# One unit of weights a step in block 0, folds first in step 7, and unit 3 inside the first attention pairs

### What does this kernel compute?

```python
def _attn_ref(q, k, v, w_phi):          # 8 x 8 heads, 576 x 64
    def phi(x):
        proj = np.einsum('bhsd,df->bhsf', x, w_phi)
        proj = proj - np.max(np.abs(proj), axis=-1, keepdims=True)
        return np.concatenate([np.exp(proj), np.exp(-proj)], axis=-1)
    q_p, k_p = (phi(q), phi(k))
    kv = np.einsum('bhsf,bhsd->bhfd', k_p, v)
    z = np.sum(k_p, axis=2)
    num = np.einsum('bhsf,bhfd->bhsd', q_p, kv)
    den = np.einsum('bhsf,bhf->bhs', q_p, z)[..., None] + 1e-06
    return num / den

def _moe_ref(x, w1, w2, w3, w_out):     # x: 4608 x 512, FF = 1024
    return ((x @ w1) * (x @ w2) @ w3) @ w_out

def _moe2_ref(x, w_gate, w1, w2):       # 8 experts
    logits = x @ w_gate
    expert_idx = np.argmax(logits, axis=1)
    ...
    for e in range(E):
        mask = expert_idx == e
        out[mask] = gate_w[mask, None] * (np.maximum(x[mask] @ w1[e], 0.0) @ w2[e])
```

### Which lines change?

- Unit 3 leaves the loop over w3 x w_out: its sums and high parts stand at the end of the first attention pair, its low parts on GpSimd in pairs two and three.
- In block 0 units 4, 5, 6, 7 take their sums and high parts in steps 2 to 5, and their low parts one step later, three ahead of the folds and four behind. The load of unit 5 stands behind that of unit 4.
- VectorE, not GpSimd, multiplies and combines the x of block 1, in steps 2 to 6 of block 0.
- In later turns no low part of the next x stands ahead of step 7's folds; low parts, gates, places and slots are interleaved after the last product, the logits are spread otherwise, and TensorE waits for the slots ahead of P2 of the next block and not at the end of the turn. In the last turn `places` on TensorE stands behind the `x2_product`.

```diff
-LOGITS_AT = (4, 4, 5, 5, 5, 5, 4, 0)
-LAST_LOGITS_AT = (4, 4, 8, 8, 8, 0, 0, 0)
+LOGITS_AT = (3, 4, 5, 6, 6, 5, 3, 0)
+LAST_LOGITS_AT = (5, 5, 8, 8, 6, 0, 0, 0)
-UNIT_AT = {2: 5, 3: 4, 5: 6, 6: 7}
-SUMS_AT = {1: 5, 2: 4, 4: 6, 5: 7}
-RANK = (0, 1, 2, 3, 5, 4, 6, 7)
+UNIT_AT = {2: 4, 3: 5, 4: 6, 5: 7}
+LOWS_AT = {3: 4, 4: 5, 5: 6, 6: 7}
@@ GpSimd, step of stage 1, and ahead of the pairs
+                if before(b, c, 1) and not before(b, c, 3):
+                    unit_low(pool, m, AHEAD - 1, range(4) if not before(b, c, 2) else range(4, NP))
-            for j in range(AHEAD):
+            for j in range(AHEAD - 1):
                 unit_low(pool, m, j)
@@ ScalarE and VectorE, loop over w3 x w_out
-                if j in (1, 2, 4, 5):
-                    unit_high(act, m, (1, 2, 4, 5).index(j))
+                if j in (1, 2, 4):
+                    unit_high(act, m, (1, 2, 4).index(j))
...
@@ their step of stage 1, at its end
+                if not before(b, c, 1):
+                    unit_high(act, m, AHEAD - 1)
...
+                else:
+                    unit_sums(dve, m, AHEAD - 1)
@@ DMA queue, first_turn
-                load_unit(sp, m, t, 5)
                 sp.wait_ge(x_lo, NP)
                 load_x(sp, m, 1)
                 load_rec(sp, m, 1, 0, rin[:, 0], r_in[0])
                 load_rec(sp, m, 1, 1, rin[:, 1], r_in[1])
                 sp.wait_ge(p_mm[3], 1)
                 load_unit(sp, m, t, 4)
+                load_unit(sp, m, t, 5)
@@ GpSimd, stage 2
             pool.sem_inc(lists_free, 1)
-            x_prepared(1)
             with pool.Fori(1, NB - 1) as i:
@@ ScalarE, turn
-                        if j == 2:
+                        act.wait_ge(p_mm[3], {2: 1, 3: 1, 4: 3, 5: 4}[j])
+                        if j == 3:
                             act.wait_ge(m["num_done"], 4 * PAIRS)
-                        else:
-                            act.wait_ge(p_mm[3], {3: 1, 5: 3, 6: 4}[j])
-                        if j == 6:
+                        if j == 5:
                             stored(act, m, 3)
                         unit_high(act, m, UNIT_AT[j])
@@ VectorE, turn
+            def first_x(j):
+                if 2 <= j < 6:
+                    c = j - 2
+                    dve.wait_ge(x_in, 192 + 64)
+                    dve.wait_ge(r_in[c % 2], 32 * (c // 2) + 32)
+                    dve.tensor_tensor(raw[c], raw[c], rin[:, c % 2].rearrange("p (t n) -> p t n", t=2), ALU.mult
+                                      ).then_inc(x_norm, 1)
+                if j == 6:
+                    dve.wait_ge(x_norm, 2 * DC)
+                    combine_t3(dve, m, xst)
+                    combine_t1(dve, m, xst, 1)
+                    combine_t2(dve, m, xst, 1)
+                    combine_t4(dve, m, xst, 1)
+
             def turn(i, more):
                 for j in range(FC):
                     if j >= 1:
                         product_t1(i, j - 1)
-                    if j == 7 and more:
-                        x_lows(i + 1, B11, T1)
+                    if not has_before(i) and j in LOWS_AT:
+                        unit_low(dve, m, LOWS_AT[j], range(3))
                     if has_before(i) or j > 0:
                         sum_c11(dve, m, i, j)
                         sums_c12_c22(dve, m, i, j)
+                    if not has_before(i) and j in LOWS_AT:
+                        unit_low(dve, m, LOWS_AT[j], range(3, NP))
+                    if not has_before(i) and j in UNIT_AT:
+                        unit_sums(dve, m, UNIT_AT[j])
                     if j >= 1:
                         low(i, j - 1)
                     product_t2(i, j)
                     if not has_before(i):
-                        if j in UNIT_AT:
-                            unit_low(dve, m, UNIT_AT[j])
-                        if j in SUMS_AT:
-                            unit_sums(dve, m, SUMS_AT[j])
-                        if j == 3:
+                        if j == 1:
                             inverse(dve, m, B - 1, m["eps_added"])
+                        first_x(j)
                         continue
...
-                    if j == (7 if more else 5):
+                    if j == 5 and not more:
                         gates(i - 1)
...
                 product_t1(i, FC - 1)
                 if more:
-                    x_lows(i + 1, T2)
+                    x_lows(i + 1, B11, T1)
                 low(i, FC - 1)
+                if has_before(i) and more:
+                    gates(i - 1)
                 if more:
-                    x_lows(i + 1, B21, B22, T3, T4)
+                    x_lows(i + 1, T2, B21)
                 if has_before(i) and more:
                     places(i - 1)
                     slots(i - 1)
+                if more:
+                    x_lows(i + 1, B22, T3, T4)
@@ TensorE, turn
                             products_p1_p5(nc, pe, m, i, j)
+                            pe.wait_ge(slots_done, i)
                             product_p2(nc, pe, m, i, j)
...
-                    if j == 5 and not more:
-                        places(i - 1)
                     if LAG <= j < FC - 1:
                         x2_product(i, j - LAG, range(BQ))
+                    if j == 5 and not more:
+                        places(i - 1)
...
-                if has_before(i) and more:
-                    pe.wait_ge(slots_done, i)
```

More of the change, by code:

```diff
@@ L251, in set_ready @@
         else:
-            pe.wait_ge(m["wc_lo"], NP * RANK[j] + NP)
+            pe.wait_ge(m["wc_lo"], NP * j + NP)
     elif j not in RESIDENT:
@@ L277, in store_unit @@
 def store_unit(sp, m, j):
-    sp.wait_ge(m["wc_lo"], NP * RANK[j] + NP)
+    sp.wait_ge(m["wc_lo"], NP * j + NP)
     slot = STAGED[j] if j < AHEAD else SLOT_OF[j]
@@ L296, in unit_sums @@
     dve.tensor_tensor(raw[S3], raw[A11], raw[S3], ALU.subtract).then_inc(m["wc_sum"], 1)
-    dve.wait_ge(m["wc_sum"], 4 * RANK[j] + 1)
+    dve.wait_ge(m["wc_sum"], 4 * j + 1)
     dve.tensor_tensor(raw[S2], raw[S1], raw[A11], ALU.subtract).then_inc(m["wc_sum"], 1)
-    dve.wait_ge(m["wc_sum"], 4 * RANK[j] + 3)
+    dve.wait_ge(m["wc_sum"], 4 * j + 3)
     dve.tensor_tensor(raw[S4], raw[A12], raw[S2], ALU.subtract).then_inc(m["wc_sum"], 1)
@@ L308, in unit_high, with unit_low @@
         if k >= S3:
-            act.wait_ge(m["wc_sum"], 4 * RANK[j] + {S3: 2, S1: 2, S2: 3, S4: 4}[k])
+            act.wait_ge(m["wc_sum"], 4 * j + {S3: 2, S1: 2, S2: 3, S4: 4}[k])
         act.copy(split[:, 0, k], plain[:, k]).then_inc(m["wc_hi"], 1)
-def unit_low(eng, m, j):
+def unit_low(eng, m, j, parts_of=range(NP)):
     split, plain = unit_slot(m, j)
-    eng.wait_ge(m["wc_sum"], 4 * RANK[j] + 4)
-    for k in range(NP):
-        eng.wait_ge(m["wc_hi"], NP * RANK[j] + k + 1)
+    eng.wait_ge(m["wc_sum"], 4 * j + 4)
+    for k in parts_of:
+        eng.wait_ge(m["wc_hi"], NP * j + k + 1)
         eng.tensor_tensor(split[:, 1, k], plain[:, k], split[:, 0, k].bitcast(F32), ALU.subtract).then_inc(m["wc_lo"], 1)
@@ L621, in step @@
                     return
+                if c == 3:
+                    store_unit(sp, m, 3)
                 if c == 2:
@@ L680, in _ @@
             store_unit(sp, m, 2)
-            store_unit(sp, m, 3)
             pairs(sp, step)
@@ L893, in _ @@
                 w34_low(j)
-                if j in (1, 2, 4, 5):
-                    unit_sums(dve, m, (1, 2, 4, 5).index(j))
+                if j in (1, 2, 4):
+                    unit_sums(dve, m, (1, 2, 4).index(j))
             def maxima(b, c, g):
@@ L1290, in first_turn @@
                 sp.wait_ge(p_mm[3], 3)
-                sp.wait_ge(m["wc_hi"], NP * RANK[4] + 1)
-                sp.wait_ge(m["wc_sum"], 4 * RANK[4] + 1)
+                sp.wait_ge(m["wc_hi"], NP * 4 + 1)
+                sp.wait_ge(m["wc_sum"], 4 * 4 + 1)
                 load_unit(sp, m, t, 6)
                 sp.wait_ge(p_mm[3], 4)
+                sp.wait_ge(m["wc_hi"], NP * 5 + 1)
+                sp.wait_ge(m["wc_sum"], 4 * 5 + 1)
                 stored(sp, m, 3)
@@ L1416, in scatter_ids @@
             def scatter_ids(i):
-                pool.wait_ge(slots_done, i + 1)
+                pool.wait_ge(slots_done, i + 2)
                 pool.sem_inc(places_seen, 1)
@@ L1761, in _ @@
             dve.sem_inc(lg_done, 2)
+            dve.sem_inc(slots_done, 1)
             count = [0]
@@ L2035, in _ @@
             dve.tensor_tensor(first_of, rq[:, 4], col, ALU.subtract).then_inc(slots_done, 1)
-            dve.wait_ge(slots_done, NB)
+            dve.wait_ge(slots_done, NB + 1)
             dve.wait_ge(lines_set, 1)
@@ L2173, in ids_by_place @@
             def ids_by_place():
-                pe.wait_ge(slots_done, NB)
+                pe.wait_ge(slots_done, NB + 1)
                 pe.wait_ge(idr_in, 16)
@@ L2220, in turn @@
                         if j == 6 and not more:
-                            pe.wait_ge(slots_done, i)
+                            pe.wait_ge(slots_done, i + 1)
```

(4 more changed lines are left out.)

### What does the profiler show before the change?

One profiled execution on the slowest core, in us unless ns is written; L12 is line 12 of the kernel. 1 busy time (PEld: TensorE's weight loads), 2 busy tenths in 40 slices (PEclk: granted clock), 3 DMA queues, 4 the chain that ended last, 5 costly groups with the idle time before them and its releaser, 6 DMA issues. The chain is left out here.

```text
span 1477.5 us, 34106 instructions
## 1 busy us (share of the span) xinstructions
PE 1439.1 (97%) x9252; PEld 1306.9 (88%) x9253; DVE 1126.3 (76%) x2343; ACT 768.1 (52%) x1812; POOL 565.5 (38%) x714
## 2 busy tenths in 40 slices
PE   9899999999997999999999999999999999999998
PEld 8899999999996899898998989888788878888887
DVE  6588888888866787888878787885877777777553
ACT  5587888788852323233232223324476666665542
POOL 6657666769832021212312122313233333323332
PEclk9999999999998999999999999999999999999999
DMA  7684444453736859797888979685577767775432
GB/s 261 241 169 105 108 102 113 116 151 101 248 98 232 292 177 221 228 233 205 247 175 257 182 220 223 196 240 134 174 225 243 238 214 239 241 224 184 152 129 73
DMA packets 137903, 281.24 MB, mean 190 GB/s; under 512 B 59136, under 2 KB 88576, under 8 KB 133618
## 3 DMA queue, kind: packets, MB, share of 16 engines
q1 hardware_dynamic: 130258, 260.31, 62.7%
q0 software_dynamic: 7584, 20.17, 4.1%
HBM read 217.24 MB, written 64.23 MB: 191 GB/s over the span
## 5 line engine op out<-in xcount | busy, mean ns | idle before, releaser
L199 PE MATMUL bank<-big,xs 128*128 (+1 forms) x2100 | 482.0, 391 | 4.1 <-DVE xs L1934 1.5
L199 PEld LDWEIGHTS bank<-big,xs 128*128 128x128 f32 x2100 | 393.9, 188 | 88.5 <-issue 5.5
L199 PEld LDWEIGHTS bank<-xs,big 128*128 128x128 f32 x3024 | 373.4, 193 | 30.5 <-DVE big L319 11.8
L199 PE MATMUL bank<-xs,big 128*128 128x256 f32 x3024 | 377.9, 285 | 21.3 <-DVE big L319 10.6
L199 PE MATMUL bank<-big 128*128 128x512 f32 (+1 forms) x1632 | 336.0, 349 | 0.0
L199 PEld LDWEIGHTS bank<-big 128*128 128x128 f32 (+1 forms) x1632 | 252.2, 165 | 30.8
L985 PE MATMUL bank<-bigf 128*128 128x66 f32 (+1 forms) x1152 | 150.7, 272 | 4.1 <-ACT bigf L770 4.1
L1408 POOL TENSOR_TENSOR arena<-arena,rin 128x512 f32<-128x512 f32 x32 | 46.1, 1450 | 276.0 <-DMA rin<-rec_scratch 203.2
L985 PEld LDWEIGHTS bank<-bigf 128*128 128x128 f32 x1152 | 144.8, 194 | 5.1 <-issue 4.4
L388 ACT COPY evict<-bank 128x256 f32<-128x256 f32 x72 | 26.9, 373 | 233.5 <-PE bank L199 233.5
L770 ACT ACTIVATE bigf<-arena 128x256 f32<-128x256 f32 (+1 forms) x320 | 110.3, 399 | 52.2 <-DVE arena L913 46.0
(11 more groups left out here) (227 smaller groups left out, 1831.5 us busy)
## 6 DMA issues: line engine op xcount, KB each, us to landing
big<-w_scratch SPq DMA_DIRECT2D x51, 1792.0 KB, 11.0
arena<-we SPq DMA_DIRECT2D x32, 1024.0 KB, 5.9
arena<-h_scratch SPq DMA_DIRECT2D x148, 128.0 KB
kqraw<-kq SPq DMA_DIRECT2D x32, 576.0 KB, 3.9
h_scratch<-xsf SPq DMA_DIRECT2D x36, 512.0 KB
w_scratch<-big SPq DMA_DIRECT2D x7, 1792.0 KB, 7.6
xT_scratch<-arena SPq DMA_DIRECT2D x32, 288.0 KB
rows_scratch<-arena SPq DMA_DIRECT2D x36, 256.0 KB
```

The source lines that it names most:

```text
L199: ins = nc.tensor.matmul(out, left[a], right[b], start=first and n == 0, stop=last and n == 2, **more)
```

### How long did it take before?

| | |
|---|---|
| median of 3 runs | 1480.09 us (1478.67 to 1480.89) |
| the profiled execution, its span | 1479.28 us, 1477.5 us |
| busy: PE, DVE, ACT, POOL | 97%, 76%, 52%, 38% |
| mean granted TensorE clock | 0.991 |

### What did the forecast say?

TensorE, busy for 97% of the span, was taken to bound the kernel. Removed waits of 3.8 + 13.2 + 7.5 = 24.5 us, less 3 given back, net 21 to 22, took 1480.1 to about 1458 us, range 1451 to 1468.

### What happened to the run time?

Run time went down by 1.1%.

| | before | after |
|---|---|---|
| median | 1479.38 us (1478.0 to 1480.89, 4 runs) | 1462.58 us (1459.42 to 1466.08, 4 runs) |
| ratio, 95% interval | | 0.9887 [0.9862, 0.9912] |
| span of the profiled execution | 1477.5 us | 1460.7 us |
| busy: PE, DVE, ACT, POOL | 97%, 76%, 52%, 38% | 98%, 77%, 52%, 38% |
| mean granted clock | 0.991 | 0.996 |

What follows compares the result with a forecast made beforehand.

Steps and rivals of the forecast that it cites:

- the waits that were priced: TensorE's waits at the three places touched (first pair's exponentials, block 0's low parts, step 7's folds), 23.1 us in sum.
- The turns: Step 7 of seven turns: P4 waits 8.7 us for the folds; moving low parts behind them removes about 7.5 us.
- Block 0: Units' low parts: 10.6 us of TensorE waits and 2.6 us of slow clock both go, 13.2 us removed.
- The give-back of block 0: Unit 4's late load holds up an eviction, 1.5 to 3 us; combining next x on VectorE may cost another 1.
- The opening: First attention pair: exponentials wait behind unit 3 on ScalarE and VectorE; moving unit 3 behind them removes all 3.8 us.
- TensorE would wait for the slots: End of each turn, before P2: strongest way to be slower, 4 us in each of seven turns, 1486 us; slower chance 0.03.

### Why was the prediction right in sum and off in its parts?

The forecast was 1458 us (1451 to 1468): 1480.1 less 24.5 us of removed waits, with 3 us given back. 1462.6 us was measured, 16.8 us gained (13 to 20 by the interval of the ratio, 0.9887 [0.9862, 0.9912]). TensorE does bound the kernel, and the waits that were priced did go. The main cause is block 0: with GpSimd's work on the next x out of VectorE's way it became about 9 us shorter. The turns, whose folds no longer wait, gave 7 to 9 us.

Ten kernels were traced, and most share a stretch's code with the kernel before or with the changed one. So each stretch can be compared over several executions (us, means in brackets; the first number is that of the kernel itself; executions with a late store in the opening or with stalls in the later blocks are left out there):

| stretch | code as before | code as changed | forecast, gain | gain by the means |
|---|---|---|---|---|
| start to block 0 | 419.70, 418.65 (419.2) | 416.65, 419.82, 420.37, 422.82, 418.66, 422.12, 415.95 (419.5) | 3.8 | -0.3 |
| block 0 | 79.54, 77.82, 78.75 (78.7) | 72.49, 68.45, 69.48, 68.67, 68.54 (69.5) | about 10 | 9.2 |
| blocks 1 to 7 | 452.84, 455.72, 456.23, 456.66 (455.4) | 446.31, 446.93 (446.6) | 7.5 | 8.7 |

**Block 0, the main cause.** The forecast said that GpSimd's work on the next x slows VectorE's low parts, that a gap of 8.3 us and 2.6 us of half clock come of it, and that about 10 us net would be gained. With the x of block 1 moved to VectorE and nothing else, seven low parts took 2.43 us in place of 6.68, the gap shrank from 8.32 to 1.63 us, and block 0 from 79.54 to 70.31 us. In the kernel before GpSimd was busy for 5.15 of the 6.7 us of these low parts, with the DMA idle; in the other it did nothing. That is the mechanism, shown alone in block 0; the run as a whole took 1532.0 us, for stalls in later blocks that the change does not have. That the units are spread over the steps is not seen to add to it: 68.45 to 72.49 us with it, 70.31 without. The Trainium skill, page "SBUF — State Buffer", section "Who interferes with whom", says that an operation of VectorE with both inputs in SBUF contends with GpSimd's reads for a shared port pair, and that the second to start is held up; the trace agrees, with the 6.68 and 2.43 us, though it does not show the port.

**The give-back of block 0.** The forecast put 1.5 to 3 us on unit 4's late load, which would hold up an eviction, and 1 us on combining x. The place was right, and so as a rule was the size: with this block 0 TensorE waited 2.0, 2.0, 2.2 and 3.0 us for ScalarE's evictions in four kernels. In the changed kernel's own trace it was 4.5: the load landed at 438.9 us, P6 waited 2.89 us, the same happened once more with unit 6 (1.64 us), and the clock fell to 0.68 of full from 440 to 444 us. So its 72.49 us is the longest of the five. Asking for unit 4 first left one wait of 1.3 us, and a block 0 of 67.55 us. Combining x shows no cost: TensorE waits for nothing in that step.

**The opening, the step that failed.** The forecast counted all 3.8 us as gone, in the words "It moves behind them, and I count all 3.8 as gone". With unit 3 moved alone the kernel took 1478.16 us, a ratio of 0.9995 [0.9985, 1.0005]: nothing. The wait went, with the half clock behind it, but the store of unit 3 moved as well, into the fourth pair, and the next k and q came late behind it: 3.2 us of wait near 108 us, and reduced clock after it. With the store in pair 22 the same move took 1472.83 us, 6.7 us less by the ratio (0.9955 [0.9940, 0.9969]). The forecast looked at the waits at the old place of the work and not at what its transfers meet at the new one.

**The turns.** The forecast took 7.5 us off the waits for folds in step 7. They fell from 8.7 to 0.8 us, and blocks 1 to 7 from 452.84 to 446.31 us. Without the turns' part the ratio is 0.9935, with it 0.9887. Some 5 us more were there to be had: TensorE waited 3.4 us for weights, and in one block ran 1.5 us longer at half clock after such a wait. The cause is the order on VectorE after the last product. Three low parts of the next x stand behind places and slots, so x is asked for 0.1 to 0.3 us ahead of the block's mark, where the kernel before asked 3.1 to 4.7 us ahead. The weights for step 4 are asked for 5.8 us after the mark and are needed 24.2 us after it. In blocks 2 to 7 of the changed kernel they landed after 23.3 to 26.1 us, past 24.2 in just the three blocks that waited. With x asked for 2.2 to 2.5 us ahead of the mark they landed after 18.7 to 21.5 us, no such wait was left, and blocks 1 to 7 took 440.57 us. Moving the gates' store behind unit 3's load, with x still late, left 5.0 us of such waits. The forecast had feared this stretch for another reason, that TensorE would wait for the slots; no such wait is in the trace.

**The sum.** The forecast's net gain was 21 to 22 us; less the 3.8 us of the opening it is 17 to 18, and 16.8 was measured. Of the changed kernel's one trace the parts are 3.05 + 7.05 + 6.53 + 0.17 = 16.8, but the opening's 3.05 was luck of that execution (seven executions with this opening began block 0 between 415.95 and 422.82 us), and so was the long block 0. The range held because the step that failed was small next to block 0 and the turns, which came out near their sizes.

### What carries over to other kernels?

When work moves to another place, follow its loads and stores too: here a store of 1.8 MB took back all that moving its unit had gained, and an x asked for some 3 us later brought 3.4 us of new waits and a stretch at half clock. Where an engine that is off the critical path shares the time with the one on it, compare the same operation in both states in the trace before the schedule is changed: 6.68 against 2.43 us for seven equal operations was the heart of the main cause. Before a part of one trace's difference is called a gain, look at the same stretch in other traces with the same code: the opening looked 3.05 us shorter and was worth nothing. In a queue served in order, what frees a buffer decides when the next load goes out, so the last user of a buffer is to come ahead of work that only feeds later steps.

### What did the runs show of the hardware?

- VectorE and GpSimd side by side: seven fp32 `tensor_tensor` of 128x256 on VectorE took 6.68 us beside GpSimd's of 128x512 (1.32 us each), and 2.43 us alone.
- Moving one piece of work from GpSimd's code ahead of its loop to VectorE's, without touching the loops, cost VectorE 7 to 12 us of standing still in each of six turns (ratio 1.0356). It stood between two folds with nothing to wait for, and the instruction queue q14 moved 59 packets and not 29. The Trainium skill, page "Runtime: NRT & Kernel Launch", section "Instruction fetch mechanics", says that an engine holds two blocks of its code and that a branch out of them has to fetch by DMA first; the trace agrees in kind, by the count of packets, but the DMA moved nothing in the last 2 us of the stall looked at, and VectorE started again together with GpSimd, so no run here shows that this is the cause.
- A wait of 1.88 us for loaded weights was followed by a stretch at half clock in one block of the changed kernel (42 products in 6.78 us and not 5.3), where waits of 1.62 and 2.46 us in the kernel with unit 4's load first were not (5.30 us each).
- In all seven kernels that store unit 3 early, the wait for k and q near 107 us lay between 1.8 and 4.5 us. Block 0 began at 415.95 us after a wait of 1.8, at 416.65 after one of 2.2 and at 422.82 after one of 4.5, but at 422.12 after one of 3.0, so this wait is part of the spread and not all of it.
